# One 196-column product per score block over keys laid in line with their sinks, and another order of the first loads

## The chip, the cores and the metric

One core of one Trainium2 chip runs the whole program. The metric is the device time of one execution in microseconds (us); lower is better.

## What is computed

```python
def _attn_ref(q, k, v, n_sink, window):          # q, k, v: (2, 8, 768, 64) f32; n_sink 4, window 128
    scores = 1 / sqrt(D) * matmul(q, k^T)
    is_sink = pos[None, :] < n_sink
    rel = pos[:, None] - pos[None, :]
    keep = is_sink | ((rel >= 0) & (rel < window))
    scores = where(keep, scores, -1e9)
    a = softmax(scores)
    return matmul(a, v)

def _moe_ref(x, w_in, w_out, a, b):              # x (1536, 512), w_in (512, 2048), w_out (2048, 512)
    h = x @ w_in
    P = a[0] + a[1] * h + a[2] * h**2 + a[3] * h**3
    Q = 1.0 + abs(b[0]) * abs(h) + abs(b[1]) * h**2
    return (P / (Q + 1e-6)) @ w_out

def _moe2_ref(x, w_in, w_out):
    h = maximum(x @ w_in, 0.0)
    return (h * h) @ w_out
# out = _moe2_ref(_moe_ref(attention))
```

## The kernel before

Attention works on 12 blocks of 128 queries (2 batches of NT = 6 blocks). A block has 8 heads in 4 pairs; the two heads of a pair lie on partitions 0 to 63 and 64 to 127. A query sees at most its own block, the block before it and the 4 sinks, so each half block of 64 queries needs 196 key columns (COLS). Everything is f32.

Per pair of heads, `scores` (lines 382 to 409) multiplies the queries with the keys. It does so in two groups of four products, one product for each half block and head: 128 columns at line 400, 68 columns at line 407. The keys come from the host as two segments of 64 keys and 4 sinks each, so the 128 columns are two pieces of 64 with a gap. VectorE (`mask_scores`, L761) adds the mask and takes the row maximum, ScalarE (`exp_pair`, L606) takes the exponentials, TensorE transposes them (`turn_p`, L432), ScalarE copies the transposed block of two pairs out of PSUM (`copy_turned`, L613), and TensorE multiplies with the values (`weigh_values`, L460). VectorE normalises (L741 to L747), TensorE transposes the result (`turn_x`, L469). GpSimd lays the values of each block out (`lay_values`, L330, L331, L334) and, between two blocks, splits weights of the perceptrons in high and low parts (L361, L363).

The order on every engine is written by hand, and engines meet at semaphores. TensorE's loop over i (lines 562 to 579) is: scores of block i, transposes of half of block i-1, values of the second half of block i-2, transposes of the rest of block i-1, values of the first half of block i-1, `turn_x` of block i-2. The values of block i wait for `v_laid`, which GpSimd raises after the copy of L331. All loads are issued by SyncE's queue (SP) in one written order (lines 269 to 287): four half loads of block 0 (L271), keys and queries of block 1 (L243, L246), values of block 0 (L257) with two small loads of sink values (L260), two coefficient loads (L274, L275), then keys and queries of block 2, and from there blocks, values and weights in turn. Value buffers (VB = 3), query buffers (3) and weight buffers (4) make SP wait for earlier work.

After attention TensorE runs the two perceptrons as f32r products of 512 columns (L502, L520, L542), `up` of the first tiles being mixed with the last attention steps.

Of the kernel before, what the change touches and what calls it, by code (L numbers as in the profile page):

```python
# [20 lines left out]
def sink_attention_two_mlps(nc: bass.Bass, n_sink, q_f, k_f, v_t, w_in_1, w_out_1,  # L21
# [20 lines left out]
    KSEG = 2 * PART  # L42
# [18 lines left out]
    with ctx:  # L61
# [19 lines left out]
        k_sb = sb("k_sb", [128, NT, PAIRS, KSEG], scope=att)  # L81
# [4 lines left out]
        vp_sb = sb("vp_sb", [PART, VB, 2, HEADS, VD], scope=att)  # L86
# [90 lines left out]
        def fl(ap):  # L177

            return ap.bitcast(f32)
# [29 lines left out]
        CONSTS = 12  # L209
# [28 lines left out]
        def _(sp):  # L238
            def load_qk(i):
# [3 lines left out]
                sp.dma_start(k_sb[:, t], k_f[i]).then_inc(k_in[t], 16)  # L243
# [4 lines left out]
            def load_v(i):  # L248
# [8 lines left out]
                sp.dma_start(v_sb[:, u], heads(here, here + BLK)).then_inc(v_in[u], 16)  # L257
                if t < VB:
                    for j in range(2):
                        sp.dma_start(vp_sb[HB:PART, u, j, :, 0:D], heads(0, NS)[:, :, 0:D]).then_inc(v_in[u], 16)  # L260
# [8 lines left out]
            for j in range(4):  # L269
                dst, src = ((k_sb, k_f), (q_sb, q_f))[j % 2]  # L270
                sp.dma_start(dst[:, 0, HALVES[j // 2]], src[0, :, HALVES[j // 2]]).then_inc(first_in[j], 16)  # L271
            load_qk(1)
            load_v(0)
            sp.dma_start(coef[:, 0:4], coef_a.partition_broadcast(128)).then_inc(coef_in, 16)  # L274
            sp.dma_start(coef[:, 4:6], coef_b.partition_broadcast(128)).then_inc(coef_in, 16)  # L275
            load_qk(2)
            n = 0
            for i in range(2, NB):
                if i + 1 < NB:
                    load_qk(i + 1)  # L280
                load_v(i - 1)
                while n < w_pace(i):
                    load_weights(*W_ORDER[n])
                    n += 1
# [12 lines left out]
        def _(pool):  # L297
# [12 lines left out]
            keep(low, every, slice(BLK, BLK + HB), ALU.is_ge, 0, -1, 1)  # L310
            keep(low, slice(1, 2), slice(BLK + HB, COLS), ALU.is_ge, 0, -1, 1)
            keep(high, every, slice(0, BLK), ALU.is_ge, HB, -1, 1)
            keep(high, every, slice(BLK, BLK + HB), ALU.is_gt, 0, 1, -1)
            pool.wait_ge(consts, 7)

            nc.gpsimd.memset(mask[low, 0, 0:BLK], MASKED).then_inc(consts, 1)
            nc.gpsimd.memset(mask[low, 0, BLK:BLK + NS], 0.0).then_inc(consts, 1)
            nc.gpsimd.memset(mask[low, 0, BLK + HB:COLS], MASKED).then_inc(consts, 1)
            nc.gpsimd.memset(mask[high, 0, BLK:COLS], MASKED).then_inc(consts, 1)
            pool.wait_ge(consts, 11)  # L320
# [616 lines left out]
```

## Time and profile before

| | us |
|---|---|
| median of 3 runs | 613.65 |
| lowest, highest | 611.55, 613.76 |
| the profiled execution | 614.05 |
| its span in the trace | 612.3 |

The profile gives for each engine the busy time and its share of the span; matmuls overlap, and their ends are modelled. PE is TensorE's product stream, PEld its loads of the stationary operand, which lie beside it. An f32 product shows as two records. Granted clock 1.00 is TensorE at 2.4 GHz, 0.50 at 1.2 GHz. The span is 1.75 us shorter than the execution's time; attention fills its first 76 us, and the two perceptrons the rest.

### The profile page before, as it was taken

The numbers are of one execution on the slowest core, as the hardware profiler recorded it, in microseconds if no ns is written. First come the engines' busy times: TensorE is split into PE (matmuls) and PEld (weight loads), VectorE is DVE, ScalarE is ACT, GpSimd is POOL, SyncE is SP. The second block draws the span as 40 slices with busy tenths as digits, with TensorE's granted clock in tenths as the row PEclk, the third lists the DMA queues.
The fourth block names the chain that finished last, engine by engine and source line by source line (L and its number), as shares of the span: only waits on it lengthen the run. The fifth ranks groups of instructions, "written<-read, shape, count | busy, mean of one in ns | idle before, by whom it ended". The sixth has DMA issues, their size and how long they took to land.

```text
span 612.3 us, 10596 instructions
## 1 busy us (share of the span) xinstructions
PE 600.3 (98%) x4220; PEld 496.4 (81%) x4220; DVE 390.7 (64%) x741; ACT 305.7 (50%) x533; POOL 147.9 (24%) x170
## 2 busy tenths in 40 slices
PE   7998999999999999999999999999999999999997
PEld 6877888777888888888888888888888888888886
DVE  4678889999999998879998664444222222222222
ACT  5786875767787777667776341222222222212221
POOL 3777914221000000000004578874000000000000
PEclk9899999999999999999999999999999999999999
DMA  6577521111000000000001233330010000100001
GB/s 216 195 222 230 166 60 52 52 35 52 1 1 1 1 0 2 0 2 0 1 1 35 70 98 92 101 89 0 1 69 1 0 1 0 71 1 0 1 0 69
DMA packets 17185, 30.44 MB, mean 50 GB/s; under 512 B 2544, under 2 KB 3056, under 8 KB 17136
## 3 DMA queue, kind: packets, MB, share of 16 engines
q1 hardware_dynamic: 17136, 29.76, 15.8%
q8 instruction: 33, 0.54, 0.4%
q14 instruction: 16, 0.13, 0.1%
HBM read 26.61 MB, written 3.15 MB: 49 GB/s over the span
## 4 chain that ended last, share of the span: by engine, by line
PE 94%; issue 3%; ACT 2%; SPq 1%; DMA 1%
PE ps L502 43%; PE ps L520 22%; PE ps L542 21%; PE ps L460 3%; PE ps L432 2%; PE ps L400 1%; ACT pt_sb L613 1%; PE ps L469 1%; DMA k_sb<-in_k_f_dram 1%; PE ps L407 0%; ACT p_sb L606 0%; SPq L271 0%; SPq L260 0%; ACT raw L716 0%; SPq L274 0%
## 5 line engine op out<-in xcount | busy, mean ns | idle before, releaser
L502 PE MATMUL ps<-x_hi,wi_hi 128*128 128x512 f32 x384 | 150.2, 391 | 0.0
L502 PE MATMUL ps<-x_hi,wi_lo 128*128 128x512 f32 x384 | 150.0, 391 | 0.0
L502 PE MATMUL ps<-x_lo,wi_hi 128*128 128x512 f32 x384 | 149.4, 389 | 0.0
L865 DVE TENSOR_TENSOR g_lo<-pv,g_hi 128x512 fp32r<-128x512 f32 x48 | 35.3, 735 | 172.0 <-ACT g_hi L705 172.0
L705 ACT ACTIVATE g_hi<-pv 128x512 fp32r<-128x512 f32 x48 | 30.4, 633 | 198.3 <-PE ps L542 190.4
L520 PE MATMUL ps<-g_hi,wo 128*128 128x512 f32 x384 | 127.4, 393 | 0.5
L542 PE MATMUL ps<-wo,g_hi 128*128 128x512 f32 x384 | 126.1, 390 | 0.0
L520 PEld LDWEIGHTS ps<-g_hi,wo 128*128 128x128 f32 x384 | 72.1, 188 | 18.5 <-issue 3.6
L502 PEld LDWEIGHTS ps<-x_lo,wi_hi 128*128 128x128 f32 x384 | 72.5, 189 | 15.3
L502 PEld LDWEIGHTS ps<-x_hi,wi_lo 128*128 128x128 f32 x384 | 72.1, 188 | 15.1
L542 PEld LDWEIGHTS ps<-wo,g_hi 128*128 128x128 f32 x384 | 72.1, 188 | 15.1
L502 PEld LDWEIGHTS ps<-x_hi,wi_hi 128*128 128x128 f32 x384 | 72.1, 188 | 15.0
L520 PE MATMUL ps<-g_lo,wo 128*128 128x512 f32 x192 | 74.7, 389 | 0.0
L542 PE MATMUL ps<-wo,g_lo 128*128 128x512 f32 x192 | 74.7, 389 | 0.0
L361 POOL TENSOR_SCALAR wi_hi<-raw 128x512 fp32r<-128x512 f32 x32 | 19.8, 618 | 194.8 <-PE ps L520 187.6
L663 ACT ACTIVATE g_hi<-pv 128x512 fp32r<-128x512 f32 x48 | 30.4, 633 | 49.2 <-DVE pv L795 34.4
L363 POOL TENSOR_TENSOR wo<-raw,wo 128x512 fp32r<-128x512 f32 x32 | 45.0, 1408 | 37.1 <-ACT wo L669 35.1
L861 DVE TENSOR_TENSOR pv<-qs 128x512 f32<-128x512 f32 x48 | 48.2, 1005 | 0.0
L363 POOL TENSOR_TENSOR wi_lo<-raw,wi_hi 128x512 fp32r<-128x512 f32 x32 | 47.0, 1468 | 2.7
L770 DVE SCALAR_TENSOR_TENSOR qs<-qs,cf,qa 128x512 f32<-128x512 f32 x48 | 45.2, 941 | 1.8 <-ACT qs L625 1.8
L542 PEld LDWEIGHTS ps<-wo,g_lo 128*128 128x128 f32 x192 | 36.2, 189 | 7.6
L520 PEld LDWEIGHTS ps<-g_lo,wo 128*128 128x128 f32 x192 | 36.2, 189 | 7.5
(64 smaller groups left out, 795.1 us busy)
## 6 DMA issues: line engine op xcount, KB each, us to landing
raw<-in_w_in_dram SPq DMA_DIRECT2D x32, 256.0 KB, 3.0
raw<-in_w_out_dram SPq DMA_DIRECT2D x32, 256.0 KB, 2.7
v_sb<-in_v_t_dram SPq DMA_DIRECT2D x12, 264.0 KB
out_dram<-raw SPq DMA_DIRECT2D x12, 256.0 KB, 2.3
k_sb<-in_k_f_dram SPq DMA_DIRECT2D x11, 272.0 KB, 4.9
q_sb<-in_q_f_dram SPq DMA_DIRECT2D x11, 256.0 KB, 5.1
k_sb<-in_k_f_dram SPq DMA_DIRECT2D x2, 136.0 KB, 2.2
q_sb<-in_q_f_dram SPq DMA_DIRECT2D x2, 128.0 KB, 2.7
```

What stands on the lines that cost most here:

```text
L361: nc.gpsimd.tensor_scalar(hi, raw[:, n % RAWS, :], 1.0, 0.0, ALU.mult, ALU.add).then_inc(w_hi, 1)
L363: nc.gpsimd.tensor_tensor(lo, raw[:, n % RAWS, :], fl(hi), ALU.subtract).then_inc(w_lo, 1)
L432: last = nc.tensor.transpose(ps[0:end - c, T_BANKS[half], to:to + HB], p_sb[rows, i % PB, 2 * g + a, c:end], ident[rows, rows])
L460: last = nc.tensor.matmul(ps[rows, bank, c:c + D + 1], pt_sb[0:keys, p // 2 % (PTB // 2), half, p % 2, a, part, :], values, start=(h % 4 = ...
L502: last = nc.tensor.matmul(ps[:, bank, :], wt[:, f, w], xt[:, d, t], start=(k == 0), stop=(k == 3 * KT - 1))
L520: last = nc.tensor.matmul(ps[:, j, :], wt[:, w], gt[:, n % 2, :], start=(f == 0 and k == 0), stop=(f == FT - 1 and k == 2))
L542: last = nc.tensor.matmul(ps[:, j, :], gt[:, n % 2, g], wt, start=(f == 0 and k == 0), stop=(f == FT - 1 and k == 2))
L663: nc.scalar.activation(g_hi[:, n % 2, :], pv[:, n % 2, :], ACT.Copy).then_inc(ghi_done, 1)
L705: nc.scalar.activation(g_hi[:, n % 2, :], pv[:, n % 2, :], ACT.Copy).then_inc(ghi2_done, 1)
L770: nc.vector.scalar_tensor_tensor(out=qs[:, u, :], in0=qs[:, u, :], scalar=cf[:, 5:6], in1=qa[:, u, :], op0=ALU.mult, op1=ALU.add).then_inc ...
L861: nc.vector.tensor_tensor(pv[:, n % 2, :], r, r, ALU.mult).then_inc(sq2_done, 1)
L865: nc.vector.tensor_tensor(g_lo[:, n % 2, :], pv[:, n % 2, :], fl(g_hi[:, n % 2, :]), ALU.subtract).then_inc(glo2_done, 1)
```

## The change

The host now lays each block's keys as 128 keys and 4 sinks in line (132 columns a pair). `k_sb` gets one more slot in front, holding zeros, and block t goes to slot t+1, so that the window of a half block is one run of 196 columns across two slots. `scores` issues four products of 196 columns for a pair, in place of four of 128 and four of 68. The order of the 196 columns changes with it, and so do the mask, the pieces that `turn_p` transposes (three of four are now 128 wide, before two of four) and the value tile `vp_sb`, which has 128 partitions, 60 rows of zeros, and two small loads of sink values. VectorE writes zeros and ones at the start, and SP, GpSimd and TensorE wait for them once.

The two half loads of block 0's queries are issued by ScalarE's queue instead of SP, and on SP the loads of block 2 stand ahead of the small loads of sinks and coefficients.

```diff
-    KSEG = 2 * PART
+    KSEG = BLK + NS
+    LATE = COLS - BLK
...
-        k_sb = sb("k_sb", [128, NT, PAIRS, KSEG], scope=att)
+        k_sb = sb("k_sb", [128, PAIRS, NT + 1, KSEG], scope=att)
...
-        vp_sb = sb("vp_sb", [PART, VB, 2, HEADS, VD], scope=att)
+        vp_sb = sb("vp_sb", [128, VB, 2, HEADS, VD], scope=att)
...
-                sp.dma_start(k_sb[:, t], k_f[i]).then_inc(k_in[t], 16)
+                sp.dma_start(k_sb[:, :, t + 1], k_f[i]).then_inc(k_in[t], 16)
...
+            def load_sinks(i):
...
+                    sp.wait_ge(zeros_ready, 4)
+                    for j, rows in enumerate((slice(HB - NS, HB), slice(HB, PART))):
+                        sp.dma_start(vp_sb[rows, u, j, :, 0:D], sinks).then_inc(v_in[u], 16)
...
-            for j in range(4):
-                dst, src = ((k_sb, k_f), (q_sb, q_f))[j % 2]
-                sp.dma_start(dst[:, 0, HALVES[j // 2]], src[0, :, HALVES[j // 2]]).then_inc(first_in[j], 16)
+            for j in range(2):
+                sp.dma_start(k_sb[:, HALVES[j], 1], k_f[0, :, HALVES[j]]).then_inc(first_in[2 * j], 16)
             load_qk(1)
             load_v(0)
+            load_qk(2)
+            load_sinks(0)
             sp.dma_start(coef[:, 0:4], coef_a.partition_broadcast(128)).then_inc(coef_in, 16)
             sp.dma_start(coef[:, 4:6], coef_b.partition_broadcast(128)).then_inc(coef_in, 16)
-            load_qk(2)
...
                 nc.gpsimd.memset(v_sb[:, u, :, D:VD], 1.0).then_inc(v_laid, 1)
-                nc.gpsimd.tensor_copy(vp_sb[0:HB, u, 0, :, 0:D], v_sb[0:HB, u, :, 0:D]).then_inc(v_laid, 1)
+                pool.wait_ge(v_laid, laid(i) - 1)
+                nc.gpsimd.tensor_copy(vp_sb[HB:128, u, 0, :, 0:D], v_sb[0:HB, u, :, 0:D]).then_inc(v_laid, 1)
+                pool.wait_ge(v_laid, laid(i))
...
-                near = t - 1 if t else t
                 for half in range(2):
                     outs = slice(HB * half, HB * (half + 1))
+                    first = KSEG * t + HB * half
                     for a in range(2):
                         rows = slice(D * a, D * (a + 1))
-                        keys = k_sb[rows, t if half else near, g, :].rearrange("p (j k) -> p j k", k=PART)[:, :, 0:HB]
...
-                        keys = k_sb[rows, near, g, PART:KSEG] if half else k_sb[rows, t, g, 0:PART]
-                        last = nc.tensor.matmul(ps[outs, s_bank(p, a), s_cols(p, BLK, COLS)], q_sb[rows, i % QB, g, outs], keys,
+                        keys = k_sb[rows, g].rearrange("p t c -> p (t c)")[:, first:first + COLS]
+                        last = nc.tensor.matmul(ps[outs, s_bank(p, a), s_cols(p, 0, COLS)], q_sb[rows, i % QB, g, outs], keys,
...
-                    for j, (c, end) in enumerate(((0, BLK), (BLK, COLS))):
+                    for j in range(2):
                         to = (4 * (p % 2) + 2 * a + j) * HB
                         for half in range(2):
+                            c, end = ((0, PART if half else BLK), (LATE, COLS))[j]
...
-                        steps = ((0, 0, BLK, before), (1, 0, BLK, whole), (0, 1, PART, piece), (1, 1, PART, piece_before))
+                        steps = ((0, 0, BLK, before), (1, 1, BLK, whole), (0, 1, BLK, piece), (1, 0, PART, piece_before))
...
         def _(act):
+            for j in range(2):
+                act.dma_start(q_sb[:, 0, HALVES[j]], q_f[0, :, HALVES[j]]).then_inc(first_in[2 * j + 1], 16)
             act.preload_act_table_set("natural_log_exp_and_others")
...
             nc.vector.memset(fl(idle[:]), 0.0).then_inc(idle_ready, 1)
+            nc.vector.memset(k_sb[:, :, 0], 0.0).then_inc(zeros_ready, 1)
+            nc.vector.memset(vp_sb[0:HB, :, 0], 0.0).then_inc(zeros_ready, 1)
+            nc.vector.memset(vp_sb[HB:128, :, 0, :, D:VD], 1.0).then_inc(zeros_ready, 1)
+            nc.vector.memset(vp_sb[0:PART, :, 1, :, D:VD], 1.0).then_inc(zeros_ready, 1)
...
-    keys = _np.concatenate([keys[..., :64], sinks, keys[..., 64:], sinks], axis=3)
+    keys = _np.concatenate([keys, sinks], axis=3)
```

On TensorE, the scores of block 1 and the transposes of block 0's second half stand like this before (`k_sb`, `q_sb` are keys and queries, `p_sb` the exponentials):

```order
L400 MATMUL ps<-k_sb,q_sb 64x128 [waits masked,q_in1,k_in1]
L400 MATMUL ps<-k_sb,q_sb 64x128 x3
L407 MATMUL ps<-k_sb,q_sb 64x68 x4
L400 MATMUL ps<-k_sb,q_sb 64x128 x4
L407 MATMUL ps<-k_sb,q_sb 64x68 x4
L400 MATMUL ps<-k_sb,q_sb 64x128 [waits masked]
L400 MATMUL ps<-k_sb,q_sb 64x128 x3
L407 MATMUL ps<-k_sb,q_sb 64x68 x4
L400 MATMUL ps<-k_sb,q_sb 64x128 x4
L407 MATMUL ps<-k_sb,q_sb 64x68 x4
L432 MATMUL ps<-ident,p_sb 128x64 [waits pt_ready,p_ready]
L432 MATMUL ps<-ident,p_sb 128x64
```

and like this in the changed kernel:

```order
L414 MATMUL ps<-k_sb,q_sb 64x196 [waits masked,q_in1,k_in1]
L414 MATMUL ps<-k_sb,q_sb 64x196 x7
L414 MATMUL ps<-k_sb,q_sb 64x196 [waits masked]
L414 MATMUL ps<-k_sb,q_sb 64x196 x7
L440 MATMUL ps<-ident,p_sb 128x64 [waits pt_ready,p_ready]
L440 MATMUL ps<-ident,p_sb 68x64
L440 MATMUL ps<-ident,p_sb 128x64 x3
L440 MATMUL ps<-ident,p_sb 68x64
```

32 products of a block became 16, and the transposes kept their number.

On SP's queue, behind the half loads of block 0, before:

```order
L243 DMA k_sb<-in_k_f_dram 128x544
L246 DMA q_sb<-in_q_f_dram 128x512
L257 DMA v_sb<-in_v_t_dram 128x528
L260 DMA vp_sb<-in_v_t_dram 4x8x64 x2
L274 DMA coef<-in_moe_a_dram 128x4
L275 DMA coef<-in_moe_b_dram 128x2
L243 DMA k_sb<-in_k_f_dram 128x544
L246 DMA q_sb<-in_q_f_dram 128x512
L243 DMA k_sb<-in_k_f_dram 128x544
L246 DMA q_sb<-in_q_f_dram 128x512 [waits scored]
```

and in the changed kernel:

```order
L244 DMA k_sb<-in_k_f_dram 128x4x132
L247 DMA q_sb<-in_q_f_dram 128x512
L258 DMA v_sb<-in_v_t_dram 128x528
L244 DMA k_sb<-in_k_f_dram 128x4x132
L247 DMA q_sb<-in_q_f_dram 128x512
L267 DMA vp_sb<-in_v_t_dram 4x8x64 [waits zeros_ready]
L267 DMA vp_sb<-in_v_t_dram 4x8x64
L282 DMA coef<-in_moe_a_dram 128x4
L283 DMA coef<-in_moe_b_dram 128x2
L244 DMA k_sb<-in_k_f_dram 128x4x132
```

Block 2's keys and queries moved ahead of the four small loads, the first of which now waits for VectorE, and a row of keys is now four pieces of 132 elements.

## Rows read from the trace of the kernel before

**Rows 1.** The page: busy time by engine, share of the span, instructions.
```profile
PE 600.3 (98%) x4220; PEld 496.4 (81%) x4220; DVE 390.7 (64%) x741; ACT 305.7 (50%) x533; POOL 147.9 (24%) x170
```

**Rows 2.** Windows: stretch, length, busy PE, PEld, DVE, ACT, POOL, granted clock, DMA share, GB/s.
```profile
20.00:30.00 10.00, 9.62 (x280) 8.30 (x278) 8.14 (x38) 7.19 (x15) 8.11 (x11) 1.00 0.44 141
...
76.00:86.00 10.00, 10.00 (x128) 8.06 (x127) 7.68 (x16) 7.84 (x13) 2.44 (x4) 1.00 0.38 113
```

**Rows 3.** The same view in stretches of 1 us near the start.
```profile
7.00:8.00 1.00, 0.87 (x24) 0.62 (x24) 0.74 (x6) 1.00 (x4) 0.30 (x2) 1.00 0.04 1
...
11.00:12.00 1.00, 0.06 (x3) 0.00 (x0) 0.06 (x2) 1.00 (x4) 0.00 (x0) 1.00 1.08 413
...
13.00:14.00 1.00, 0.42 (x12) 0.22 (x5) 0.53 (x3) 0.31 (x1) 0.00 (x0) 0.50 1.21 375
...
19.00:20.00 1.00, 1.00 (x32) 1.00 (x31) 0.73 (x6) 1.00 (x4) 0.89 (x2) 0.83 0.71 266
```

**Rows 4.** Timeline at the start, SP's queue and VectorE: start us, us, line.
```profile
0.86 0.27 DVE L732 MEMSET idle<- 128x256 f32 x1 [0.86 <-PEq L927]
...
1.18 0.41 SPq L271 DMA_DIRECT2D q_sb<-in_q_f_dram  x1
...
6.04 0.43 SPq L275 DMA_DIRECT2D coef<-in_moe_b_dram  x1
6.52 0.43 SPq L243 DMA_DIRECT2D k_sb<-in_k_f_dram  x1
```

**Rows 5.** Timeline: what TensorE and GpSimd wait for in the first 20 us.
```profile
12.14 0.45 PE L400 MATMUL ps<-k_sb,q_sb 64*64 64x128 f32 x8 [1.08 <-DMA k_sb<-in_k_f_dram]
...
16.06 0.12 POOL L330 MEMSET v_sb<- 128x16 f32 x1 [7.03 <-DMA vp_sb<-in_v_t_dram]
16.24 0.60 POOL L331 COPY vp_sb<-v_sb 64x512 f32<-64x512 f32 x1
```

**Rows 6.** Chain that ended last: start us, us, line (values, `turn_x`).
```profile
19.04 1.24 PE ps L460 x32
...
25.21 1.08 PE ps L460 x32
26.29 0.59 PE ps L469 x4
```

**Rows 7.** Timeline, TensorE's scores at full clock and a transposed half.
```profile
55.31 0.69 PE L432 MATMUL ps<-ident,p_sb 64*128 64x64 f32 x16
...
57.99 0.40 PE L400 MATMUL ps<-k_sb,q_sb 64*64 64x128 f32 x8
58.20 0.30 PE L407 MATMUL ps<-k_sb,q_sb 64*64 64x68 f32 x8
58.32 0.40 PE L400 MATMUL ps<-k_sb,q_sb 64*64 64x128 f32 x8
```

**Rows 8.** The same at half clock, two pairs in a row.
```profile
14.03 0.70 PE L400 MATMUL ps<-k_sb,q_sb 64*64 64x128 f32 x8 [0.61 <-DVE nmax L761]
...
14.74 0.65 PE L400 MATMUL ps<-k_sb,q_sb 64*64 64x128 f32 x8
```

**Rows 9.** Groups by line and form, 20 to 76 us: busy us, mean ns.
```profile
L432 PEld LDWEIGHTS ps<-ident,p_sb 64*128 64x128 f32 x144 | 9.0, 137 | 2.3 <-issue 1.4
L432 PEld LDWEIGHTS ps<-ident,p_sb 64*68 64x68 f32 x144 | 8.4, 111 | 0.0
```

**Rows 10.** Waits, 20 to 76 us: waiter, releaser, us in total, times, longest.
```profile
PE ps L460 <- issue: 2.9, 5, 0.8
...
PE ps L407 <- issue: 0.5, 2, 0.2
```

**Rows 11.** DMA queue, 2.5 to 4 us: packets, MB, share of 16 engines.
```profile
q1 hardware_dynamic: 403, 0.39, 81.8%
```

**Rows 12.** The same, 10 to 12 us.
```profile
q1 hardware_dynamic: 383, 0.72, 92.7%
```

**Rows 13.** Timeline, GpSimd late in attention.
```profile
54.72 0.11 POOL L330 MEMSET v_sb<- 128x16 f32 x1 [2.51 <-DMA vp_sb<-in_v_t_dram]
```

More of the change, by code:

```diff
@@ L257, in load_v @@
                 sp.dma_start(v_sb[:, u], heads(here, here + BLK)).then_inc(v_in[u], 16)
+            def load_sinks(i):
+                b, t = divmod(i, NT)
+                u = i % VB
                 if t < VB:
-                    for j in range(2):
-                        sp.dma_start(vp_sb[HB:PART, u, j, :, 0:D], heads(0, NS)[:, :, 0:D]).then_inc(v_in[u], 16)
+                    sinks = v_t[b, 0:NS, :].rearrange("p (h d) -> p h d", d=VD)[:, :, 0:D]
+                    sp.wait_ge(zeros_ready, 4)
+                    for j, rows in enumerate((slice(HB - NS, HB), slice(HB, PART))):
+                        sp.dma_start(vp_sb[rows, u, j, :, 0:D], sinks).then_inc(v_in[u], 16)
             def load_weights(m, f):
@@ L281, in _ @@
                 load_v(i - 1)
+                load_sinks(i - 1)
                 while n < w_pace(i):
@@ L309, in _ @@
             keep(low, every, slice(0, BLK), ALU.is_gt, 0, 1, -1)
[L310 to L313, printed above, removed]
+            keep(low, slice(1, 2), slice(BLK, KSEG), ALU.is_ge, 0, -1, 1)
+            keep(low, every, slice(KSEG, COLS), ALU.is_ge, 0, -1, 1)
+            keep(high, every, slice(0, HB), ALU.is_gt, 0, 1, -1)
+            keep(high, every, slice(PART, COLS), ALU.is_ge, HB, -1, 1)
             pool.wait_ge(consts, 7)
[L316 to L320, printed above, removed]
+            nc.gpsimd.memset(mask[low, 0, 0:KSEG], MASKED).then_inc(consts, 1)
+            nc.gpsimd.memset(mask[low, 0, KSEG:KSEG + NS], 0.0).then_inc(consts, 1)
+            nc.gpsimd.memset(mask[high, 0, 0:PART], MASKED).then_inc(consts, 1)
+            pool.wait_ge(consts, 10)
             nc.gpsimd.affine_select(out=ident[:], in_=ident[:], compare_op=ALU.not_equal, fill=1.0, base=0,
                                     pattern=[[-1, BLK]], channel_multiplier=1).then_inc(consts, 1)
-            nc.gpsimd.memset(vp_sb[:, :, :, :, D:VD], 1.0).then_inc(v_laid, 1)
+            pool.wait_ge(consts, CONSTS)
+            pool.wait_ge(zeros_ready, 4)
+            nc.gpsimd.affine_select(out=vp_sb[0:HB, :, 0, :, D], in_=vp_sb[0:HB, :, 0, :, D], compare_op=ALU.is_gt, fill=1.0,
+                                    base=HB - NS, pattern=[[0, VB], [0, HEADS]], channel_multiplier=-1).then_inc(v_laid, 1)
+            pool.wait_ge(v_laid, 1)
             def lay_values(i):
```

15 lines of the change are left out of this document (5 added, 10 removed).

## The prediction

> **What bounds the kernel now.** I read the busy times first, then the windows, then the chain and the waits of the stretch that the change touches. TensorE is busy for 600.3 of 612.3 us [rows 1]. From 76 us on it has no idle time [rows 2], and those products are not touched, so the change can only pay by letting attention end before 76 us; what attention gains there shifts the rest with it. Inside attention two parts differ.
>
> From 20 to 76 us a block takes about 6 us, and TensorE sets the pace: 9.62 of 10 us busy in 20 to 30 us [rows 2]. Its idle time there is mostly "issue", 2.9 us before L460 and 0.5 us before L407, 3.4 us in seven stops [rows 10]. They come every 4.7 to 5.2 us or a multiple of it, some in the middle of a run that waits for no semaphore. 280 products and 278 weight loads in 10 us [rows 2] are some 260 records from one to the next. So I take them to hang on the count of instructions rather than on data.
>
> The first 20 us are bound by loads. The DMA engines are all but empty in 7 to 8 us, at a share of 0.04, then full from 11 us on [rows 3]. SP issues block 2's keys at 6.52 us, behind the coefficients [rows 4], and TensorE waits 1.08 us for them, to 12.14 us [rows 5]. It is idle for nearly all of 11 to 12 us, and by 13 us its granted clock is 0.50, which is 1.2 GHz; it stands at 0.83 in 19 to 20 us, on its way back [rows 3]. And the values of block 1 can't be laid before 16.06 us, when their sinks have landed: GpSimd had waited 7.03 us, and copies them by 16.84 us [rows 5]. TensorE multiplies with them from 19.0 us [rows 6].
>
> **Scores.** A pair at full clock starts L400 at 57.99, L407 at 58.20 and the next pair's L400 at 58.32 us: 0.33 to 0.34 us a pair for 128 + 68 = 196 columns [rows 7]. Time goes by columns, the four products of a group run side by side on quarters of the array, and the new product has the same 196 columns. What can go is a few ns at the start of each record: between 0 and 0.01 us a pair, I take 0.006, times 48 pairs = **-0.3 us**.
>
> **Instructions.** 192 products go, each with two records and two weight loads: 768 instructions, where a block had some 328 of both kinds and now has 264. By 260 to a stop, three stops go over all of attention, about two of them after 20 us. Seven visible stops among the eleven that the interval of 5 us gives in 56 us cost 3.4 us [rows 10], so 0.31 us for one. Two of them are **-0.65 us**. From both sides: a stop can fall where TensorE waits anyhow (0), and at most all 3.4 us go.
>
> **Transposes.** Three of four pieces are 128 wide instead of two. A weight load of 128 columns takes 137 ns and one of 68 takes 111 ns [rows 9], 26 ns more for 60 columns. The 16 records of a half take 0.69 us with the last one's tail [rows 7], which leaves about 0.067 us from one of its 8 rounds to the next, less than either load, so the loads overlap with one another and with products. I take 0. If that cover is gone, each round grows by half of 26 ns: 13 ns x 8 rounds x 24 halves = 2.5 us.
> The Trainium skill ("TensorE: Matmul & The Clock Gate", section on LDWEIGHTS) gives a load the time of its columns over 1.2 GHz, and says that it scales with columns. An estimate by that page is 107 ns for 128 columns and 57 ns for 68, so 82 ns a round before and 94 ns after, +2.4 us in all. The trace's round of 67 ns is shorter than that already, so I keep 0 and make the other a rival.
>
> **Load packets.** A row of keys was one packet of 2,176 bytes and is now four of 528. In 2.5 to 4 us 403 packets carry 0.39 MB at a share of 81.8% of 16 engines [rows 11]: 1.5 x 16 x 0.818 / 403 = 49 ns for 0.97 KB. In 10 to 12 us 383 carry 0.72 MB at 92.7% [rows 12], 77 ns for 1.88 KB. A straight line gives 18 ns + 31 ns per KB, so 87 ns for 2,176 bytes and 35 ns for 528 (an estimate, beyond the rows). A block's 512 packets take 512 x 35 / 16 = 1.1 us in place of 128 x 87 / 16 = 0.7 us: +0.4 us a block, and for the two half loads +0.3 us together. From 20 us on the DMA share is 0.44 [rows 2], and keys are issued a block ahead, so this is hidden; in the first 16 us it is not.
> The Trainium skill ("DMA: Bandwidth & Descriptors", Specifications) puts line rate at transfers of 512 bytes and more; by that page 528 bytes would cost nothing extra, and the values of block 1 would land 1.5 us earlier than I reckon below.
>
> **The start.** Taking the query halves off SP moves the first products from 3.62 us to about 3.3, and VectorE's zeros don't hold anybody: by the 0.27 us for 256 elements [rows 4] the 528 of `k_sb` take 0.55 us and the 1,584 of `vp_sb` 1.7 us, so all is written by 3.5 us, and SP comes to the sinks at 4.0. Block 2's keys are issued at about 3.1 instead of 6.52 us and follow the other loads without the hole at 7 us, so they land by 9 us. TensorE then starts block 2 at 10.8 us, when it has multiplied block 0's values, not at 12.14: **1.3 us** earlier. But this isn't kept. What comes last next is the sinks and values of block 1. The same bytes stand ahead of them; the packets add 0.3 + 3 x 0.4 = 1.5 us, and the hole of 7 to 10 us gives back between 0 and 2.1 us. So they land between 15.5 and 17.6 us, I take 16.4. GpSimd now waits between its fill and its copy, +0.1 us, so TensorE can multiply from 17.3 us, where it did from 19.0 [rows 6]: -1.7 us.
> Before that it has nothing to do from 15 us, over 2 us. An idle stretch of one microsecond came before the fall of the clock [rows 3], so I expect a fall again, only later. At half clock a pair of scores takes 0.71 us (L400 at 14.03 and 14.74) [rows 8], twice as long. The values of a half then take 2.1 us where the chain has 1.24 and 1.08, `turn_x` 1.2 in place of 0.59 [rows 6], and one pair of scores loses 0.37 more: 0.85 + 0.6 + 0.37 = 1.8 us, against the 1.7 gained. I put the start at **0**, in a range of -3 to +1.
>
> **Later waits.** GpSimd waits 2.51 us for the sinks up to 54.72 us and then has no pause until 78 us [rows 13], in step with TensorE at 6 us a block. Its added wait costs 0.1 us a block. It caps what TensorE can gain between 55 and 76 us, which is little in my sum.
>
> **The sum.** 614.05 - 0.3 - 0.65 + 0 = 613.1 us against the profiled execution. That execution lies 0.4 us above the median of 613.65, so I expect a median of **612.7**.
>
> **Rivals.**
> *The clock stays up.* If block 1's sinks land by 15.5 us, or the pause finds the clock high, the 1.7 us stay and up to 1.3 more: 612.7 - 1.7 = **611.0** (609.5 to 611.7). For it: scores of block 2 now follow the values at once, and 11 to 12 us is filled. Against: the pause is only moved.
> *The stops go.* If fewer instructions let TensorE's sequencer keep ahead, the 3.4 us go and not 0.65; GpSimd's pace allows about 2.5 of them. With a start of -1: 612.7 - 1.8 - 1 = **609.9** (608.8 to 610.5). For it: the stops are missing where TensorE has a backlog, from 76 us on.
> *Late values.* The small packets cost more than the line says, the sinks land after 18.0 us instead of 16.06, and TensorE, at half clock, waits until 19 us and multiplies slowly after it. This decides from a landing of about 18.0 us on; each us later costs one. With 19 us: 612.7 + 1.9 = **614.6** (613.7 to 617), slower than before. For it: the DMA share is 1.08 and 1.21 in 11 to 12 and 13 to 14 us [rows 3], so nothing is spare there.
> *Weight loads bind the transposes*: 612.7 + 2.5 = **615.2**.
>
> **Chances.** The forecast 0.44 (611.8 to 613.6), clock up 0.26, stops gone 0.12, late values 0.13, weight loads 0.05. The range 609.2 to 615.2 leaves out parts of the last three. A measurement of this kernel can tell 0.5%, about 3.1 us, from no change, so faster means under 610.6 us: most of "stops gone", and a third of "clock up", 0.21 with a little from both together. Slower means over 616.7, the end of the late case and of weight loads: 0.05. Within 0.5%: 0.74.
>
> **What would show it.** A score pair's start-to-start 0.33 us; "issue" before TensorE's products from 20 us on 2.5 to 3 us in five stops; transposed halves still 0.69 us; block 2's scores at 10.8 us; GpSimd's fill for block 1 at 16.4 us with a pause of TensorE before it and a granted clock of 0.50 after it. The prediction is wrong if those sinks land before 15 us or after 18, if the clock never falls, or if a block between 20 and 76 us takes under 5.7 or over 6.2 us.

## The result, and the profile after

| | before | after |
|---|---|---|
| median, us | 613.7 (4 runs, 611.55 to 614.26) | 607.33 (4 runs, 607.16 to 607.55) |
| profiled execution, us | 614.05 | 607.16 |
| its span, us | 612.3 | 605.4 |

The ratio is 0.9906, 95% interval 0.988 to 0.9932. Repeated on another chip it was 607.73 against 612.94 us, 0.9909 (0.9886 to 0.9932). The change saves 5 to 6 us where 1 was forecast, and the time lies below the predicted range.

The page of the changed kernel, busy time by engine, against [rows 1]:

```profile
PE 596.0 (98%) x3836; PEld 490.5 (81%) x3836; DVE 393.0 (65%) x745; ACT 305.3 (50%) x533; POOL 148.5 (25%) x169
```

384 records of products went, and as many of weight loads. TensorE is as full as before. So the place must be found in time, not in shares. `turn_x` (L469 before, L477 after) runs once a block and marks the progress. In TensorE's timeline of the changed kernel its first one, that of block 9, and the first product of the perceptrons are:

```profile
16.57 0.66 PE L477 MATMUL ps<-ident,xn 128*128 128x128 f32 x4
...
68.57 0.66 PE L477 MATMUL ps<-ident,xn 128*128 128x128 f32 x4
68.98 0.48 PE L510 MATMUL ps<-x_hi,wi_hi 128*128 128x512 f32 x1
```

And the same three of the kernel before:

```profile
20.21 0.66 PE L469 MATMUL ps<-ident,xn 128*128 128x128 f32 x4
...
75.50 0.66 PE L469 MATMUL ps<-ident,xn 128*128 128x128 f32 x4
75.91 0.48 PE L502 MATMUL ps<-x_hi,wi_hi 128*128 128x512 f32 x1
```

From there to the end both spans have 536.4 us left. The difference of 6.93 us is made before it: 3.64 us up to the first `turn_x` (20.21 to 16.57), and 3.29 us in the **stretch** from it to that of block 9 (55.29 to 52.00). I use these two numbers for every kernel below.

**The stretch.** TensorE's waits from 20 to 76 us, against the 3.4 us of "issue" in [rows 10]:

```profile
PE ps L440 <- ACT pt_sb L623: 2.2, 8, 0.6
PE ps L468 <- issue: 0.4, 1, 0.4
```

One entry of 0.4 us is left of seven, and it is not of the old kind. The values that it delays need a copy by GpSimd, and start 0.10 us behind its end:

```profile
61.04 0.60 POOL L343 COPY vp_sb<-v_sb 64x512 f32<-64x512 f32 x1
61.74 0.34 PE L468 MATMUL ps<-v_sb,pt_sb 128*64 128x65 f32 x4 [0.41 <-issue]
```

GpSimd waits for nothing from 20 to 76 us in the changed kernel, so it is late by its own work. The new first line is a wait for ScalarE's copies, 0.18 us in most blocks; such waits came to 0.9 us before. With the stops gone, these two engines are what is late next.

The stops of the kernel before can be tied to instruction loads one by one. By the packets of the trace, each of the seven ends 1.25 to 1.62 us after an instruction load has landed. This one, the longest, follows a load that ran from 47.33 to 48.30 us:

```profile
49.55 0.22 PE L460 MATMUL ps<-vp_sb,pt_sb 68*64 68x65 f32 x1 [0.79 <-issue]
```

The DMA queues' view from 20 to 76 us has a row for instruction loads. Packets, MB and share, before and then after:

```profile
q8 instruction: 12, 0.20, 1.6%
```

```profile
q8 instruction: 10, 0.16, 1.1%
```

0.20 MB in 12 packets is some 16 KB each. In slices of 0.25 us of that view they start on average 4.8 us apart before (22.25 to 74.75 us) and 5.7 us apart after (23.5 to 74.5). The first is the interval of the stops in the prediction. In this window ten loads take the place of twelve, the two fewer that it had counted; over the stretch itself it is nine for twelve. Those that remain leave no stop in this profile.

The Trainium skill ("Runtime: NRT & Kernel Launch", Instruction fetch mechanics) says that an engine's sequencer refills itself in blocks of 16 KiB through a DMA queue of its own, and that this is mostly hidden. The size agrees with the trace's packets; hidden it is in the stretch of the changed kernel, and in the kernel before it is not.

**The start.** Windows of 1 us after the change, in the columns of [rows 3], and two of GpSimd's rows, against [rows 5]:

```profile
7.00:8.00 1.00, 0.81 (x20) 0.60 (x23) 0.92 (x8) 1.00 (x4) 0.00 (x0) 1.00 1.11 363
11.00:12.00 1.00, 1.00 (x28) 0.88 (x28) 0.23 (x2) 1.00 (x4) 0.00 (x0) 1.00 1.12 401
13.00:14.00 1.00, 1.00 (x30) 0.93 (x32) 0.93 (x7) 0.78 (x3) 0.06 (x1) 1.00 1.11 279
```

```profile
13.94 0.12 POOL L341 MEMSET v_sb<- 128x16 f32 x1 [3.02 <-DMA vp_sb<-in_v_t_dram]
14.12 0.61 POOL L343 COPY vp_sb<-v_sb 64x512 f32<-64x512 f32 x1
```

The hole in the DMA engines at 7 us is closed, TensorE has no gap in 11 to 12 us, and the granted clock stays at 1.00 throughout. The sinks of block 1 have landed by 13.94 us; 16.06 before, 16.4 forecast. TensorE never waits for a load between 4 and 20 us, only for ScalarE:

```profile
12.93 0.68 PE L440 MATMUL ps<-ident,p_sb 64*128 64x64 f32 x16 [0.22 <-ACT pt_sb L623]
...
14.87 0.68 PE L440 MATMUL ps<-ident,p_sb 64*128 64x64 f32 x16 [0.65 <-ACT pt_sb L623]
```

### The profile page after: what moved, and what is told of

The parts are those of the page before. It is cut to its first block, busy times and chain, and to the rows that moved or that the text cites. A ratio compares the mean times of both kernels' runs of the same rounds, so it can differ in the third digit from the quotient of the medians.

```text
span 605.4 us, 9836 instructions
## 1 busy us (share of the span) xinstructions
PE 596.0 (98%) x3836; PEld 490.5 (81%) x3836; DVE 393.0 (65%) x745; ACT 305.3 (50%) x533; POOL 148.5 (25%) x169
## 4 chain that ended last, share of the span: by engine, by line
PE 93%; ACT 3%; issue 2%
PE ps L510 43%; PE ps L528 22%; PE ps L550 22%; PE ps L468 2%; ACT pt_sb L623 2%; PE ps L440 1%; PE ps L414 1%; PE ps L477 1%; ACT p_sb L616 1%; ACT raw L726 0%; ACT cf L661 0%
```

## The experiments

The table comes first, since the runs are read against one another. "Stops" are TensorE's waits put down to "issue" from 20 to 76 us. Start and stretch are those of one profiled execution; each median is compared with the kernel before on the same chip.

| kernel | median, us (runs) | ratio, 95% | start | stretch | stops |
|---|---|---|---|---|---|
| before | 613.7 (4) | 1 | 20.21 | 55.29 | 3.4 |
| changed | 607.33 (4) | 0.9906 (0.988 to 0.9932) | 16.57 | 52.00 | 0.4 |
| order_only | 611.29 (10) | 0.9971 (0.9943 to 0.9998) | 17.75 | 54.57 | 2.8 |
| loads_both | 613.24 (10) | 1.0001 (0.9984 to 1.0018) | 20.94 | 55.50 | 2.3 |
| product_only | 608.54 (6) | 0.9931 (0.991 to 0.9952) | 19.24 | 52.14 | 0.7 |
| split_product | 610.9 (10) | 0.9965 (0.9949 to 0.9981) | 17.59 | 55.34 | 2.7 |
| split_half | 609.58 (7) | 0.9941 (0.9921 to 0.996) | 17.41 | 55.32 | 2.3 |
| loads_both_shift | 619.94 (5) | 1.0092 (1.0058 to 1.0126) | 23.02 | 58.58 | 4.4 |
| shifted | 614.55 (10) | 1.0024 (1.001 to 1.0037) | 23.02 | 52.65 | 1.1 |
| split_no_weights | 633.67 (1) | | 17.27 | 52.66 | 1.0 |
| before_no_weights | 635.68 (1) | | 18.25 | 52.20 | 0.7 |
| split_idle_loads | 638.53 (1) | | 17.54 | 55.45 | 2.1 |
| filled_wait | 613.79 (10) | 1.002 (1.0002 to 1.0037) | 18.34 | 58.06 | 3.6 |
| queries_sp | 608.77 (5) | 0.9925 (0.99 to 0.995) | 18.37 | 53.74 | 1.1 |
| queries_sp_again | 608.65 (8) | 0.9935 (0.9908 to 0.9962) | 16.95 | 51.94 | 0.4 |
| changed_again | 607.73 (5) | 0.9909 (0.9886 to 0.9932) | 16.60 | 52.65 | 0.8 |

The column of stops holds two kinds of wait. Some end 0.09 to 0.11 us behind a copy of values by GpSimd that the products need: all of it in changed, queries_sp, queries_sp_again and changed_again, 0.3 us of product_only, 0.5 of shifted and 0.2 of split_half. All others in the table end 1.25 to 1.62 us after an instruction load has landed. The stretch of loads_both_shift ends at 81.60 us, and 0.6 us of its stops fall behind 76 us.

### The parts apart

**order_only**: the kernel before, with the loads in the new order, all still on SP.

Of the edit, this is the part that moves a load ("..." marks what is left out, here and below):

```diff
             load_v(0)
+            load_qk(2)
+            load_sinks(0)
             sp.dma_start(coef[:, 0:4], coef_a.partition_broadcast(128)).then_inc(coef_in, 16)
             sp.dma_start(coef[:, 4:6], coef_b.partition_broadcast(128)).then_inc(coef_in, 16)
-            load_qk(2)
```

> The kernel before with one edit: the keys and queries of block 2 are issued ahead of the sinks and coefficients. Theory (the 3.6 us that the start gained come from this order: it fills the idle DMA engines at 7 us, TensorE never pauses at 11 us and its clock stays at 1.00; the other 3.3 us come from the fewer instructions): block 2's scores start at about 10.9 us instead of 12.14, the granted clock stays 1.00, turn_x of block 0 ends at about 17.8 us, and the time falls by 3 us to about 610.6, with the stops of 20 to 76 us still there at about 3.4 us. Rival 1 (the start gained from the query halves on the other queue, not from the order): no fall, 613 to 614. Rival 2 (the stops came from late loads, not from the count of instructions): the stops go as well, about 607.5. Rival 3 (the recorded forecast, that the pause and the fall of the clock only move): 613 to 614 with a clock of 0.50 from about 16 us.

**loads_both**: the same, and the two query halves on ScalarE's queue; scores and key layout as before.

```diff
+            for j in range(2):
+                sp.dma_start(k_sb[:, 0, HALVES[j]], k_f[0, :, HALVES[j]]).then_inc(first_in[2 * j], 16)
...
         def _(act):
+            for j in range(2):
+                act.dma_start(q_sb[:, 0, HALVES[j]], q_f[0, :, HALVES[j]]).then_inc(first_in[2 * j + 1], 16)
```

> The kernel before with both changes of the loads: block 2 ahead of the small loads, and the two query halves of block 0 on ScalarE's queue. Theory: as the order alone and 0.3 to 0.6 us more, since two issues of 0.47 us leave SP's queue and the first scores can start at 3.4 us: about 610.1. Rival 1 (the query halves carry the start's gain): 2 us or more below the order alone. Rival 2 (stops come from late loads): 607.

**product_only**: the changed kernel with the loads issued as before.

```diff
+                sp.dma_start(q_sb[:, 0, HALVES[j]], q_f[0, :, HALVES[j]]).then_inc(first_in[2 * j + 1], 16)
...
-            load_qk(2)
             load_sinks(0)
...
             sp.dma_start(coef[:, 4:6], coef_b.partition_broadcast(128)).then_inc(coef_in, 16)
+            load_qk(2)
...
-            for j in range(2):
-                act.dma_start(q_sb[:, 0, HALVES[j]], q_f[0, :, HALVES[j]]).then_inc(first_in[2 * j + 1], 16)
```

> The changed kernel with the loads issued as before: query halves on SP, the small loads ahead of block 2. Theory: it keeps the fewer instructions (3.3 us) and loses the start's gain, and more packets lie ahead of block 2: turn_x of block 0 ends at 20.9 us or up to 1 us later, the clock falls to 0.50 after 12 us, and the time is 610.5 to 611.5. Stops from 20 us on under 1 us. Rival (the product brings nothing by itself, the loads bring all): 613 to 615. Rival (product brings all): 607 to 608.

The wide product alone brings some 4.2 us of the median, and the stretch is the changed kernel's, 52.14 us, though the products of its first blocks wait 0.77 and 1.59 us for keys. That is 2 us better than I had expected, and the fall of the clock did not come. The order alone brings 1.8 us with an interval that reaches almost to 0. The loads as a whole, over the old products, bring nothing in the median, where I had expected 3 us. The profile of loads_both shows how that can be: its block 2 starts its scores at 11.13 us without waiting for data, and in the midst of them, between two pairs with nothing to wait for, TensorE stops (timeline):

```profile
11.74 0.30 PE L414 MATMUL ps<-k_sb,q_sb 64*64 64x68 f32 x8
15.00 0.45 PE L407 MATMUL ps<-k_sb,q_sb 64*64 64x128 f32 x8 [2.97 <-issue]
```

A stop of 2.97 us, over three times the longest of [rows 10], while the DMA engines are at a share of 1.00 to 1.10. An instruction load starts at 12.20 us and lands at 13.66 us, 1.34 us before the end of the stop. The clock is at 0.50 in 17 to 18 us. So an early load can be had without a gain, if an instruction load falls among the transfers that it brings together. This is one profile; that the other executions stop there too is not shown.

### Is it the instruction count?

**split_product**: the changed kernel with each score cut in 128 and 68 columns again, so that it has the old number of instructions over the new layout and loads. **split_half** cuts only two pairs of four, those with even g.

The edit of the first; the second has `if g % 2 == 0` in place of `if True`.

```diff
-                for half in range(2):
+                for c0, c1 in (((0, BLK), (BLK, COLS)) if True else ((0, COLS),)):
+                    for half in range(2):
...
-                        keys = k_sb[rows, g].rearrange("p t c -> p (t c)")[:, first:first + COLS]
+                            keys = k_sb[rows, g].rearrange("p t c -> p (t c)")[:, first + c0:first + c1]
```

> The changed kernel with each product of 196 columns split again in one of 128 and one of 68, all else kept: columns as in the changed kernel, 768 instructions more. Theory (count of instructions makes the stops): the start stays at turn_x ending 17.3 us, the stops of some 3 us between 20 and 76 us come back, 610 to 611. Rival 1 (the stops came with loads or values of the old kernel): stays at 607.3 to 607.8. Rival 2 (something between: stops come back only where TensorE has nothing else to wait for): 608 to 609.5.

> The changed kernel with the products of 196 columns split in 128 and 68 for two of a block's four pairs only: 384 instructions more instead of 768. With turn_x of block 0 starting at 17.6 us and that of block 9 at 72.9 us the full split took 55.3 us for the stretch, the changed kernel 52.0 us. Theory (the stops follow the count of instructions per us, and appear step by step): half of it, 53.2 to 54.2 us, time 608.5 to 609.8. Rival 1 (a threshold: stops go once TensorE's instructions come slower than some rate): 52.0 to 52.4 us, 607.5 to 608. Rival 2 (the other side of the threshold): 55 us, 610.5 to 611.

With the cut the stretch is back at 55.34 us, and 3.6 us of the median with it. With half of the cuts the median lies between the two; its interval overlaps both of theirs, which don't overlap each other. Its profile is no midpoint, and its stretch of 55.32 us is outside the 53.2 to 54.2 us that I had expected: in most blocks it keeps the changed kernel's pace and loses its time at one place. Its timeline and its windows there (TensorE, weight loads, DVE, ACT, POOL, clock, DMA share):

```profile
22.01 0.68 PE L441 MATMUL ps<-ident,p_sb 64*128 64x64 f32 x8 [2.05 <-issue]
```

```profile
20.00:21.00 1.00, 0.00 (x0) 0.00 (x0) 0.93 (x9) 0.00 (x0) 1.00 (x1) 1.00 0.22 71
21.00:22.00 1.00, 0.00 (x0) 0.00 (x0) 0.39 (x1) 0.00 (x0) 0.92 (x3) 0.93 0.03 10
22.00:23.00 1.00, 0.99 (x14) 0.88 (x16) 0.00 (x0) 0.21 (x1) 1.00 (x1) 0.50 0.00 0
```

After two idle microseconds TensorE goes on at half clock, and in 25 to 26 us the clock stands at 0.86, on its way back. A long stop costs more than its length.

**loads_both_shift** and **shifted**: loads_both and the changed kernel, each with 32 small products over zeros ahead of the first scores, to move the instruction loads against the data loads.

```diff
+            for n in range(32):
+                nc.tensor.matmul(ps[:, T_BANKS[0], 0:16], idle[:, 0:128], idle[:, 0:16], start=True, stop=True)
             def turn_half(i, u):
```

> The kernel before with both load changes, and 32 products of 16 columns (64 instructions) added right after the first idle products, ahead of any data. Without them a stop of 2.97 us stood between the second and third pair of block 2's scores at 12 to 15 us, and the clock fell after it. Theory (stops stand at fixed distances in the instruction stream, some 260 records; their length depends on what the DMA engines carry at that moment): the first stops move 64 records ahead, to the transposes and values of block 0 at 10 us, where TensorE waits for ScalarE anyhow; the 2.97 us go, the clock stays at 1.00, turn_x of block 0 starts at 17.0 to 18.0 us instead of 20.9, time 610 to 611. Rival 1 (the pause waited for data or a semaphore): it stays between the same two pairs, 613. Rival 2 (the small products themselves cost): 614.

> The changed kernel with the same 32 small products (64 instructions) after the first idle products. Theory: the stretch from turn_x of block 0 to that of block 9 stays at 52.0 to 52.5 us, since the stops vanish by the lower rate of instructions and not by a lucky place; the start can gain or lose up to 1 us by where the second stop falls: 606.8 to 608.3. Rival (the stops happened to fall on waits that TensorE has anyhow): they show again, some 1 to 3 us, 608.5 to 610.5.

As a test of the phase it failed, and both times came out far above what was expected, for the 32 products were far from small: groups of shifted, 2 to 11 us, count, busy us, mean ns:

```profile
L563 PE MATMUL ps<-idle 128*128 128x16 f32 x32 | 6.8, 356 | 0.0
```

6.83 us in all, 0.21 us each for 16 columns. They delay both starts to the same 23.02 us. That makes the pair a test of something else. With the same order of loads and the same start, and no load waited for, the two kernels differ by 5.4 us in the median, and the stretch is 58.58 us in one and 52.65 in the other. The 5.4 us are more than the wide product is worth elsewhere, since loads_both_shift also falls to half clock behind a stop of 1.65 us. The gain of the wide product needs no difference at the start.

### Instruction loads behind data loads?

**split_no_weights** and **before_no_weights**: no block of the perceptrons' weights is loaded or split during attention; all come after it, so that the total rises by over 20 us and only the stretch is compared. **split_idle_loads**: as split_no_weights, but with the DMAs of those 21 weight blocks at their old places, landing where nobody reads them.

```diff
         def w_pace(i):
-            return min(W_FIRST, (7 * (i - 2) + 2) // 3)
+            return 0
```

```diff
+                while n < min(W_FIRST, (7 * (i - 2) + 2) // 3):
+                    if n >= RAWS:
+                        sp.wait_ge(idle_in[n % RAWS], 16 * (n // RAWS))
+                    m, f = W_ORDER[n]
+                    sp.dma_start(raw[:, n % RAWS], (w_in_1, w_out_1, w_in_2, w_out_2)[m][f, :, :]).then_inc(idle_in[n % RAWS], 16)
+                    n += 1
```

> The split product again, with no perceptron weights loaded or laid during attention (their pace set to none before the last block), so that the DMA engines carry only keys, queries and values from 20 us on. The total is longer, since the weights come late; only the stretch from turn_x of block 0 to that of block 9 is read (55.3 us with the weights). Theory (a stop is a block of instructions that comes late behind loads): the stops fall from some 3 us to under 1 us and the stretch to 52.2 to 53.5 us. Rival (a stop is a fixed cost of the sequencer at each block of instructions, whatever the DMA engines carry): stops as before, 55 us.

> The kernel before, with no weight block loaded or split during attention, else unchanged (the blocks come after attention, so the total rises by about 20 us, as in the kernel with split products). If the stops are instruction fetches that wait behind loads on the DMA engines, the stretch from the first `turn_x` to that of block 9 falls from 55.3 to 52.7 us with the full number of instructions and one key row in one packet. Rival, the stretch of the kernel before has a cost of its own (the products of 128 and 68 columns, or the key layout) that stops have no part in: it stays above 54 us.

> The kernel with split products and no weight blocks worked on during attention, but with the DMAs of those 21 weight blocks put back at their old places: they land in the ring of raw blocks and are not used; the real loads and all the splitting work of GpSimd and ScalarE still come after attention. So the total is near the 633.7 us of that kernel. It tells what the weight blocks did to the stretch: if their DMAs hold back the instruction fetches, the stretch from the first `turn_x` to that of block 9 goes back from 52.7 to some 55 us, with issue stops in it. Rival, the splitting on GpSimd and ScalarE (engines that feed TensorE) was the cost: it stays 52.7 us and the stops stay away.

The windows from 20 to 70 us of before_no_weights, then of split_idle_loads:

```profile
20.00:70.00 50.00, 47.41 (x1388) 42.02 (x1381) 43.64 (x213) 40.46 (x88) 9.97 (x23) 1.00 0.39 114
```

```profile
20.00:70.00 50.00, 45.68 (x1300) 40.42 (x1297) 41.08 (x198) 38.07 (x82) 10.06 (x23) 1.00 0.69 208
```

Without the weights the split product runs the stretch in 52.66 us instead of 55.34, and the kernel before, with all its instructions and its old key layout, in 52.20 instead of 55.29, at a DMA share of 0.39. When the idle DMAs are put back under the split product, the share is 0.69 and the stretch 55.45 us. GpSimd's busy time is 10 us in both windows shown, so its splitting has no part in it. Each of the two conditions is needed: many instructions, and DMA engines busy with data. These three stand on one execution each, but the effect is some 3 us each time and they agree with split_product and shifted.

before_no_weights also shows what the wide product is worth where nothing stops: four pairs take 1.51 us there (L400 at 59.55, L432 at 61.06) and 1.49 us in the changed kernel (L414 at 63.41, L440 at 64.90).

### The clock, and the queue

**filled_wait**: the kernel before, with four products over zeros where TensorE waited for block 2's keys.

```diff
+                if i > 0 and g % 2 == 0:
+                    pe.wait_ge(masked, 2 * (p + 2 - PAIRS))
+                if i == 2 and g == 0:
+                    keep_busy(4, s_bank(p, 0))
                 if i > 0 and g == 0:
                     pe.wait_ge(k_in[t], loaded(i, NT))
                     pe.wait_ge(q_in[i % QB], loaded(i, QB))
-                if i > 0 and g % 2 == 0:
-                    pe.wait_ge(masked, 2 * (p + 2 - PAIRS))
```

The wait for `masked` moves ahead of the wait for the loads, in all blocks, since the products over zeros write where VectorE may still read.

> The kernel before, with four products over zeros (256 columns, about 0.24 us each, as the profiles show for those ahead of the first scores) between block 1's values and block 2's scores, where TensorE waited 1.08 us for keys. No load and no real instruction is moved. It tells the clock from the data. If the idle microsecond makes the clock fall: the granted clock stays 1.00 from 12 to 20 us, a score pair at 14 us takes 0.33 instead of 0.71 us, the first `turn_x` starts at 18.5 instead of 20.21 (block 1's sinks still land at 16.2 us, so the values come no earlier than that), and the median is 1.5 us under that of the kernel before. Rival, the clock falls for the load of the DMA engines or for the pauses after 15 us: it still shows 0.50 after 13 us or falls after 15, and the first `turn_x` stays at 20.2. The stretch after it stays 55.3 us in both.

The start does what was expected of the clock: 1.00 from 12 to 20 us and the first `turn_x` at 18.34, 1.87 us of the 3.64 earlier, most of it the clock (the sinks also landed 0.5 us earlier, at 15.57 us). The median gains nothing, where 1.5 us were expected. In this profile the stretch is 58.06 us, from one stop again:

```profile
34.62 0.32 PE L402 MATMUL ps<-k_sb,q_sb 64*64 64x128 f32 x2 [1.56 <-issue]
```

```profile
32.00:33.00 1.00, 1.00 (x49) 0.81 (x41) 0.97 (x2) 0.96 (x3) 0.00 (x0) 1.00 1.12 380
33.00:34.00 1.00, 0.06 (x2) 0.00 (x0) 1.00 (x8) 0.00 (x0) 0.00 (x0) 1.00 0.83 284
...
36.00:37.00 1.00, 1.00 (x26) 1.00 (x24) 0.00 (x0) 1.00 (x2) 0.92 (x2) 0.50 0.14 35
```

An instruction load starts in the first of these windows, with the DMA share at 1.12; TensorE runs dry at 33 us, and its clock is at 0.50 from 36 to 39 us. That block takes 8.94 us, and 6.24 in the kernel before.

The other reason why the median gains nothing is in the executions of the kernel before themselves. Each has a mean granted clock. Of the 70 that ran beside these experiments, 46 have 0.999 or more, and their median is 613.0 us; 18 have about 0.997, median 612.9; 6 have 0.994 or less, median 614.9. The profiled execution was of the last sort (0.994), and its fall at the start, 6.8 us at half clock, takes 0.006 off the mean by itself. So the clock that the start lost in its trace is not lost in most executions; before_no_weights shows the same data wait, 1.01 us at 12.08 us, with the clock at 1.00 after it.

**queries_sp**: the changed kernel with block 0's query halves on SP again. It was run a second time beside the changed kernel.

```diff
             for j in range(2):
                 sp.dma_start(k_sb[:, HALVES[j], 1], k_f[0, :, HALVES[j]]).then_inc(first_in[2 * j], 16)
+                sp.dma_start(q_sb[:, 0, HALVES[j]], q_f[0, :, HALVES[j]]).then_inc(first_in[2 * j + 1], 16)
...
-            for j in range(2):
-                act.dma_start(q_sb[:, 0, HALVES[j]], q_f[0, :, HALVES[j]]).then_inc(first_in[2 * j + 1], 16)
```

> The changed kernel with block 0's query halves issued by SP again, one behind each key half, and nothing else. It tells what the move to ScalarE's queue is worth. If it is worth nothing: 607.3 us median within 0.5, block 2's scores at 11.15 us and the first `turn_x` at 16.57 within 0.2, since SP's two extra issues (0.6 us each) are covered by the block 0 work. Rival, the two queues fill the DMA engines sooner and this is a part of the gain: block 2's loads and the sinks come some 1.2 us later, TensorE waits for them again, first `turn_x` at 17.8, 608.5 us. In both the stretch from the first `turn_x` to that of block 9 stays 52.0 us, because the instruction count is that of the changed kernel.

> The changed kernel itself, beside the one with block 0's query halves on SP, on the same chip. What is open is the queue's part of the median: the two ratios so far, 0.9906 and 0.9925, have intervals that overlap. If the queries on ScalarE's queue are a part of the gain in most executions: 607.4 us here, 1.2 us or more under the other one, with block 1's sinks landing near 13.9 us in this profile and near 16.2 us in the other. Rival, the two profiles fell apart by chance: both medians within 0.5 us of each other, about 608, and the landing times of the sinks vary between 14 and 16 us in either.

> The changed kernel with block 0's query halves issued by SP, one behind each key half. If the queue matters: 608.7 us, sinks of block 1 at 16.2 us, TensorE waiting a microsecond for them, and now and then a half clock after it. Rival: within 0.5 us of the changed kernel in the same call, with sinks anywhere between 14 and 16 us.

GpSimd's row for the landing of block 1's sinks in the first profile of queries_sp, and TensorE's wait behind it (put down to "issue", but it ends with GpSimd's copy of 16.37 to 16.98 us):

```profile
16.19 0.12 POOL L342 MEMSET v_sb<- 128x16 f32 x1 [4.48 <-DMA vp_sb<-in_v_t_dram]
...
17.08 0.34 PE L469 MATMUL ps<-v_sb,pt_sb 128*64 128x65 f32 x4 [1.14 <-issue]
```

SP issues those sinks at 10.12 us in place of 9.14, and they land 2.25 us later. The clock is at 0.50 from 18 to 21 us. The landing, the pause and the fall are what I had forecast for the changed kernel, the first two to 0.2 us. The fall comes so late that it costs little before the first `turn_x`, at 18.37 us; it is paid in the stretch, where the first block takes 7.09 us against 5.74. In the second profile the sinks landed at 14.84 us and the first `turn_x` starts at 16.95 us; changed_again has 13.84 and 16.60. Over both times queries_sp ranges from 607.52 to 612.64 us, the changed kernel from 607.01 to 608.02. Side by side the medians are 0.9 us apart, and the intervals of the ratios overlap. So the queue move narrows the spread in these 13 and 9 executions, and is probably worth about a microsecond at the median, which the intervals leave open.

The Trainium skill ("DMA: Bandwidth & Descriptors", Issuing engines are not separate DMA queues) says that issuing from several engines saves only the sequencer's time, which is usually small. The time saved is 0.98 us here, and in the first profile it wasn't small: it decided whether the sinks came before TensorE wanted them.

## Why the prediction was wrong

**What bounds the kernel, and where a gain must fall**: right. All was won before 76 us, and the rest of the span is equal to 0.1 us.

**Scores**, -0.3 us forecast: right. 0.02 us a block, 0.24 us over twelve.

**Transposes**, 0 forecast: right. A half takes 0.68 us, with three of four loads 128 wide (138 ns each in the groups). The rival of weight loads did not come.

**Load packets**, +0.4 us a block forecast: about twice too much. By the rows the price of a packet looks right. From 2.5 to 4 us the changed kernel has, in the columns of [rows 11]:

```profile
q1 hardware_dynamic: 582, 0.29, 81.8%
```

1.5 x 16 x 0.818 / 582 = 34 ns for 0.50 KB, where the line of 18 ns + 31 ns per KB gives 33.5. But a second queue is at work there (the share of both is 1.24), and such a mean holds the time for which packets stand in each other's way. From 4 to 16 us a packet of 528 bytes takes 28 ns at the median, one of 2,176 bytes (before) 88 ns. Four small ones cost 24 ns more than a large one, which is 0.2 us a block.

528 bytes in 28 ns are 19 GB/s for an engine, 2,176 in 88 ns are 25. The rule of the Trainium skill ("DMA: Bandwidth & Descriptors", Specifications) that line rate begins at 512 bytes isn't borne out by these two.

**Instructions**, -0.65 us forecast, about -3 measured: this is the step that failed most. I counted the stops rightly (ten loads for twelve) and then priced them in proportion, 3.4 us over eleven, as if each had a fixed cost of its own. The runs show none. What an instruction load costs depends on how fast TensorE uses up instructions and on what data stands in the DMA engines with it: 3.4 us at one load in 4.8 us and a DMA share of 0.65 (20 to 70 us), nothing at one in 5.7 us and 0.71 (0.3 us in product_only and 0.6 in shifted, with the same products), and 0.7 us at the old count and 0.39. That the margin is the time between two loads is my reading of these; the runs show that both conditions are needed, not how far ahead the sequencer asks. My rival "the stops go" had this mechanism, at 0.12. Its cap, GpSimd's pace at 2.5 us, was set too low but is real: GpSimd is busy 46.73 of 50 us after the change and never waits, and TensorE waits for it, 0.41 us in this profile, 0.85 in changed_again and 1.08 in the first of queries_sp. It is the next limit of the stretch.

**The start**, 0 forecast, -3.64 us in the profile: wrong at "the same bytes stand ahead of them". When the sinks of block 1 had landed, 3.59 MB had moved before the change, and 3.08 MB after it (2.82 on SP's queue and 0.26 on the other). The loads up to theirs, by the page's sizes of 256 and 264 KB for a block's three and 8 KB for a sink load, are 2.7 MB; what moves beyond that are loads issued later, which share the engines. Up to the landing the DMA engines were busy 0.712 x 16.06 = 11.4 us before and 0.804 x 13.94 = 11.2 us after, so they stood idle 4.6 and 2.7 us (an estimate, for the share can pass 1). The closed hole gave back 1.9 us, near the 2.1 that I had as the upper end, and the shorter run of later bytes paid for the small packets. So they landed at 13.94 us, out of my bounds of 15.5 to 17.6, and the pause from 15 us, the fall of the clock and its 1.8 us never came. Two smaller misses: the first scores start at 3.81 us, not 3.3 (3.62 before), and block 2's at 11.15, not 10.8. queries_sp shows how near the forecast landing was: a microsecond more on SP brought it about in one profile of two.

And the size of the start's gain was not fully real. Up to 1.9 us of it is a clock that fell in the profiled execution of before and in few others. In the medians, product_only has 4.2 us of the gain, and all that concerns the loads adds some 1.5 us (ratios 0.9931 and 0.9906), which the two intervals don't tell from nothing.

**The sum by what was measured**: 614.05 - 3.64 (start) - 3.29 (stretch) = 607.1 us, against 607.16. In the stretch TensorE's idle time fell from 4.30 to 2.71 us: 3.0 us of stops went, and 1.3 us of waits for ScalarE came. Its busy time fell from 50.99 to 49.29 us. The scores are 0.2 us of that. The rest was lost between products in pieces that the waits don't list; it goes when the weights' loads go, for before_no_weights, with all the old products, is busy for 49.61 us of its stretch.

The range failed because it took the two rivals below the forecast, the clock and the stops, one at a time, and both came. That both hang on how full the DMA engines are is my reading.

## What to carry to other kernels

Where a profile shows "issue" stops at equal counts of instructions, look at the DMA queue's row for instruction loads and at the data share beside it, and price fewer instructions by both ends: nothing, or all of the stops. First set aside the "issue" waits that end 0.1 us behind another engine's copy; they are waits for that engine. Where instruction loads are late, taking small instructions away or thinning out the data loads each worked alone here. When loads are reordered, count the bytes that will have moved by the landing, later ones too, and check one execution's clock against the others before a fall of the clock goes into a sum.

## What was not expected of the hardware

A stop behind an instruction load can be 2.97 us long (loads_both) at a DMA share of 1.00 to 1.10, where the kernel before never shows more than 0.8 after 20 us. From 20 to 76 us, in all the profiles here, every such stop ends 1.25 to 1.62 us after the load has landed, whether it lasts 0.15 or 2.05 us. A pause of TensorE of 1.56 or 2.05 us was followed by half clock for some 3 us more. But the length of the pause alone doesn't tell these cases apart: after 1.08 us the clock was at 0.50 in the kernel before, after 1.01 us it stayed at 1.00 in before_no_weights, and after 1.59 us it stayed at 1.00 in product_only. A product of 16 columns on the whole array took 0.21 us in a row of its like, near the 0.24 us of one of 256 columns (1.91 us for eight). The 32 weight loads beside the 32 small products fill 6.9 us too, so they seem to set the pace.
